# A two-layer MLP behind a gated scan: one reciprocal a step later, an operand rounded ahead of the squares, the last tile's copies and last square reordered

## What was changed

`x2_round` is issued before `squares` in its step instead of after it (ScalarE). The second of four quarter-tile reciprocals of the gate moves from the step `s == 1` to `s == 2` (VectorE). In the last tile, the copy of the tile before out of `y2` moves from the step of `squares(88)` into `squares(89)`, behind its relu. The last group's plain square is made before its rounded one, and into `p_sb` instead of over the relu.

```diff
--- before.py
+++ after.py
@@ -29,6 +29,7 @@
     HEAD = S - (TILES - 1) * TOK
     GROUPS = TILES * STEPS
     LAST = GROUPS - LAG_RELU
+    LAST_TILE = GROUPS - STEPS
     WQ = 4
     CQ = FC // WQ
     assert KD == 2 and STEPS == 8 and HEAD % 4 == 0 and FC * D == KD * FF
@@ -127,6 +128,10 @@
 
             return h2 if n < STEPS and n % 2 else h1
 
+        def square_of(m):
+
+            return p_sb[:, 0, :, :] if m == GROUPS - 1 else relu_sb[:, :, 0:wide(m)]
+
         def g1lo_wait(eng, n):
 
             if n < STEPS:
@@ -339,10 +344,16 @@
                 act.wait_ge(up2_done, m + 1)
                 g2_wait(act, m - 1)
                 act.activation(relu, h2[:, :, 0:tok], ACT.Relu).then_inc(relu_done, 1)
+                if m == LAST_TILE + 1:
+
+                    y_copy(TILES - 2)
                 act.wait_ge(relu_done, m + 1)
+                if m == GROUPS - 1:
+                    act.activation(square_of(m), relu, ACT.Square).then_inc(square_done, 1)
                 need(act, down2_done, m - 1)
                 act.activation(g2[0][:, m % 2, :, 0:tok], relu, ACT.Square).then_inc(g2hi_done, 1)
-                act.activation(relu, relu, ACT.Square).then_inc(square_done, 1)
+                if m < GROUPS - 1:
+                    act.activation(square_of(m), relu, ACT.Square).then_inc(square_done, 1)
 
             def linear_parts(n):
                 h = h1_of(n)[:, :, 0:wide(n)]
@@ -382,10 +393,10 @@
                     reciprocal(n - 1)
                 if n == GROUPS + 2:
                     x2_round(t - 1)
+                if s == 2 and 0 <= t - 1 < TILES - 1:
+                    x2_round(t - 1)
                 if layer1(n - LAG_RELU):
                     squares(n - LAG_RELU)
-                if s == 2 and 0 <= t - 1 < TILES - 1:
-                    x2_round(t - 1)
                 if layer1(n):
                     linear_parts(n)
                 if s == 7 and t + 1 < TILES:
@@ -398,7 +409,7 @@
                     exp_gate(1, 0)
                 if s == 1 and t + 1 < TILES:
                     exp_gate(t + 1, 1)
-                if s == 3 and 0 <= t - 2 < TILES - 1:
+                if s == 3 and 0 <= t - 2 < TILES - 2:
                     y_copy(t - 2)
                 if s == 4 and t + 1 < TILES:
                     affine_gate(t + 1, 0)
@@ -469,7 +480,7 @@
                 nc.vector.tensor_tensor(lo, p, r, ALU.mult).then_inc(g1lo_done, 1)
 
             def g2_rest(m):
-                act2, hi, lo = relu_sb[:, :, 0:wide(m)], g2[0][:, m % 2, :, 0:wide(m)], g2[1][:, m % 2, :, 0:wide(m)]
+                act2, hi, lo = square_of(m), g2[0][:, m % 2, :, 0:wide(m)], g2[1][:, m % 2, :, 0:wide(m)]
                 dve.wait_ge(down2_done, m - 1)
                 dve.wait_ge(g2hi_done, m + 1)
                 dve.wait_ge(square_done, m + 1)
@@ -507,8 +518,8 @@
                 if layer1(n - 1):
                     quotient(n - 1)
                 if t + 1 < TILES:
-                    if s in (0, 1, 3, 4):
-                        reciprocal_part(t + 1, (0, 1, 3, 4).index(s))
+                    if s in (0, 2, 3, 4):
+                        reciprocal_part(t + 1, (0, 2, 3, 4).index(s))
                     if s in (5, 6):
                         scan(t + 1, s - 5)
                     if s == 7:
```

## What the kernel has to compute

```python
def _attn_ref(x, f_logit, lower_bound):
    sig = 1.0 / (1.0 + np.exp(-f_logit))
    f = lower_bound + (1.0 - lower_bound) * sig
    for t in range(S):                      # S = 6080, D = 256
        h = f[:, t] * h + (1.0 - f[:, t]) * x[:, t]
        y[:, t] = h
    ...
def _moe_ref(x, w_in, w_out, a, b):         # w_in 256 x 2048, w_out 2048 x 256
    h = x @ w_in
    P = a[0] + a[1] * h + a[2] * h**2 + a[3] * h**3
    Q = 1.0 + np.abs(b[0]) * np.abs(h) + np.abs(b[1]) * h**2
    return (P / (Q + 1e-06)) @ w_out
def _moe2_ref(x, w_in, w_out):
    r = np.maximum(x @ w_in, 0.0)
    return (r * r) @ w_out
```

## Baseline

| | |
|---|---|
| median of 3 runs | 1124.93 us (1122.35 to 1128.16) |
| profiled execution: its time, its span | 1124.51 us, 1122.7 us |
| TensorE matmul busy | 1060.4 us, 94% |
| VectorE busy | 977.5 us, 87% |
| ScalarE busy | 886.5 us, 79% |
| GpSimd busy | 246.4 us, 22% |
| TensorE busy, 200 to 900 us | 99.6% of each 100 us |

### One profiled run, no edit

How to read it: one execution, slowest core, us unless ns; L and a number is a source line. 1 busy time by engine, 2 the same in 40 slices (tenths; PEclk the granted TensorE clock), 3 DMA queues, 4 the chain that set the end, 5 groups by cost and what they waited for, 6 DMA issues and landing times.

```text
span 1122.7 us, 12086 instructions
## 1 busy us (share of the span) xinstructions
PE 1060.4 (94%) x4608; PEld 876.0 (78%) x4608; DVE 977.5 (87%) x818; ACT 886.5 (79%) x894; POOL 246.4 (22%) x108
## 2 busy tenths in 40 slices
PE   3756999999999999999999999999999999999998
PEld 2545787888888888888888888888888888888876
DVE  7998899899899999899899989989989989878622
ACT  6766888878878888888888788888878887787654
POOL 1323332212122121212122121212122121212000
PEclk9888999999999999999999999999999999999999
DMA  9100000001000001001001000000000000000000
GB/s 319 51 19 19 1 17 22 17 10 29 20 9 29 20 10 29 1 20 38 1 20 35 4 19 20 19 19 19 20 20 19 19 20 1 1 19 1 1 19 19
DMA packets 16600, 27.83 MB, mean 25 GB/s; under 512 B 1184, under 2 KB 6048, under 8 KB 16544
## 3 DMA queue, kind: packets, MB, share of 16 engines
q1 hardware_dynamic: 15856, 25.80, 7.3%
q10 hardware_dynamic: 688, 1.28, 0.3%
HBM read 20.84 MB, written 6.23 MB: 24 GB/s over the span
## 4 chain that ended last, share of the span: by engine, by line
PE 70%; DVE 19%; issue 5%; ACT 5%; DMA 0%; DVEq 0%; ACTq 0%
PE h L216 36%; PE y L216 35%; DVE p_sb L451 3%; DVE lin_sb L448 3%; DVE g_hi L458 3%; DVE gate_sb L417 2%; DVE q_sb L460 2%; DVE p_sb L467 2%; DVE g_lo L469 2%; ACT q_sb L353 1%; ACT lin_sb L351 1%; ACT relu_sb L341 1%; DVE x_lo L441 1%; ACT relu_sb L345 1%; DVE relu_sb L464 0%
## 5 line engine op out<-in xcount | busy, mean ns | idle before, releaser
L550 POOL TENSOR_TENSOR g_lo<-relu_sb,g_hi 128x1024 fp32r<-128x1024 f32 (+1 forms) x85 | 203.4, 2393 | 717.1 <-ACT q_sb L353 697.7
L216 PE MATMUL h<-x_hi,win_hi 128*128 128x512 f32 (+1 forms) x768 | 302.5, 394 | 35.6 <-DVE x_lo L491 16.5
L216 PE MATMUL y<-g_hi,wout_hi 128*128 128x512 f32 (+1 forms) x768 | 302.6, 394 | 23.6 <-POOL g_lo L543 14.3
L216 PE MATMUL h<-x_lo,win_hi 128*128 128x512 f32 (+1 forms) x768 | 300.7, 392 | 0.0
L216 PE MATMUL y<-g_hi,wout_lo 128*128 128x512 f32 (+1 forms) x768 | 300.7, 391 | 0.0
L216 PE MATMUL y<-g_lo,wout_hi 128*128 128x512 f32 (+1 forms) x768 | 300.6, 391 | 0.0
L216 PE MATMUL h<-x_hi,win_lo 128*128 128x512 f32 (+1 forms) x768 | 300.2, 391 | 0.0
L341 ACT ACTIVATE relu_sb<-h 128x1024 f32<-128x1024 f32 (+1 forms) x96 | 97.8, 1019 | 166.2 <-PE h L216 151.9
L216 PEld LDWEIGHTS h<-x_hi,win_hi 128*128 128x128 f32 x768 | 146.7, 191 | 67.4 <-issue 21.7
L216 PEld LDWEIGHTS y<-g_hi,wout_hi 128*128 128x128 f32 x768 | 146.0, 190 | 60.5 <-issue 16.4
L448 DVE TENSOR_TENSOR lin_sb<-lin_sb,h 128x1024 f32<-128x1024 f32 (+1 forms) x96 | 115.8, 1206 | 77.0 <-ACT q_sb L353 76.9
(11 more groups left out here) (40 smaller groups left out, 957.0 us busy)
## 6 DMA issues: line engine op xcount, KB each, us to landing
gate_sb<-f_logit_dram SPq DMA_DIRECT2D x22, 256.0 KB, 2.6
hid_sb<-x_dram SPq DMA_DIRECT2D x11, 512.0 KB, 3.7
out_dram<-y_sb SPq DMA_DIRECT2D x10, 512.0 KB, 2.8
wout_raw<-moe_w_out_dram SPq DMA_DIRECT2D x8, 512.0 KB, 10.3
win_raw<-moe_w_in_dram SPq DMA_DIRECT2D x6, 512.0 KB, 9.3
win_raw<-moe_w_in_dram ACTq DMA_DIRECT2D x2, 512.0 KB, 6.9
out_dram<-y_sb SPq DMA_DIRECT2D x2, 256.0 KB, 2.0
hid_sb<-x_dram SPq DMA_DIRECT2D x1, 448.0 KB, 7.1
```

Source lines behind the costliest of these rows:

```text
L216: last = nc.tensor.matmul(dst, w[wi], m[mi], start=start and i == 0, stop=stop and i == 2)
L550: nc.gpsimd.tensor_tensor(lo, act2, hi.bitcast(F32), ALU.subtract).then_inc(g2lo_done, 1)
```

## A guess before measuring

The prediction took TensorE to bound the kernel, so only its waits could be won. Its terms, 1.75 + 4.4 + 2.0 + 1.2 + 0.8 = 10.2 us (about 0.9%), gave 1114.8 us, with a range of 1111 to 1120.5 us.

## On the chip

New time over old: 0.9867, so faster.

| | before | after |
|---|---|---|
| median | 1124.75 us (1122.35 to 1128.16, 4 runs) | 1110.27 us (1110.15 to 1110.56, 4 runs) |
| span of the profiled execution | 1122.7 us | 1108.7 us |

The ratio is 0.9867 (95% interval 0.9847 to 0.9886): faster by 14.5 us, 1.3%. That is on the forecast side, but just under the lower end of the forecast range, 1111 us, and 4.3 us past the forecast gain of 10.2 us. The runs of the kernel before are scattered, in groups near 1122.4, 1125 and 1128 us, and those of the changed kernel agree within 0.4 us. Against the fastest run of before the gain is 12.1 us.

The account below looks back on a forecast made before the run.

Parts of the forecast that it names:

- The waits that can be won: TensorE hardly stops in steady tiles; reachable waits: 7.2 us for x_lo, 2.0 us for last tile's relu, 0.8 us before last down product.
- The price of the nine later x_lo stops: TensorE's x_lo waits after the longest one: 7.2 - 2.8 = 4.4 us, all counted as gained.
- Which engine held those nine stops: ScalarE rounds x_hi (about 1 us) behind the squares; rounding first fits its 1.30 us idle time, winning all 4.4 us.
- The first x_lo wait: Longest x_lo wait, 2.8 us at 111; moving the reciprocal directly ahead of VectorE's subtraction one step back wins 1.75 us.
- That the later reciprocal adds no new wait: On VectorE, the reciprocal lands in a step where VectorE waits anyway, so no new wait is added.
- the wait at the relu: Last tile: the output copy stood ahead of a ready relu; putting the relu first takes away 2.0 us.
- the low clock behind it: Twelve matmuls behind the relu wait took 4.58 us against 2.72; two thirds of 1.86 us counted, 1.2 us.
- The last square: Before the last down product: a square into a free buffer removes a 1 us activation, covering the 0.8 us wait.
- The way in which the forecast could have ended slower: Later reciprocal delays VectorE's first tiles, TensorE stops longer and runs more at low clock: about 1129 us; slower by over 0.5%: 0.02.

## Looking back

### Why the kernel gained 14.5 us, and where the forecast of 10.2 us was short

The main cause is the second of the gate's four reciprocals, which the change makes one step later. In every steady tile VectorE made this reciprocal of 1.75 us directly ahead of the subtraction that gives x_lo, the low part of layer two's input, and TensorE stood still until that was done. With the reciprocal one step later as the only change, the kernel went from 1125.24 to 1115.75 us, 9.5 us beside the 14.5 of the whole change. In the two traces, which differ by 8.4 us, 6.7 us lie at the x_lo stops and what follows them (1.5 us up to 180 us and 5.2 us later), and 1.6 us come from a low clock in the last tile that this execution happened not to have. With everything but the move of the reciprocal, the kernel took 1120.48 us and kept all ten x_lo waits, 7.2 us, unchanged.

Point by point:

- **The waits that can be won.** The forecast took TensorE for the bound of the steady tiles, with three kinds of waits in reach. Right: nine of ten x_lo waits, the wait for the relu and the last one are gone, and from 200 to 900 us TensorE ran 3,091 matmuls instead of 3,069.
- **The price of the nine later x_lo stops, counted as 4.4 us from the list of waits.** This term failed by the most: it measured 7.1 us. With 7.1 in place of 4.4 us the forecast would have been 1112.1 us, inside its range. A stop that was listed with 0.42 us moved the next matmul back by 0.59 us and those after it by another 0.12 us. The list counts idle time from the end of the last matmul (0.39 us long), but matmuls in a stream start every 0.227 us, so 0.16 us of each stop is shown as busy. The Trainium skill, "TensorE: Matmul & The Clock Gate", section "Step-by-step: what each phase is for", says that in a stream the drain of one matmul overlaps the fill of the next, so that the spacing is shorter than a single matmul's latency. The rows agree: 0.39 us long, 0.227 us apart.
- **Which engine held those nine stops.** The forecast gave them to ScalarE's rounding behind the squares, with the reciprocal as a matter of the first wait alone. That attribution failed. In a steady tile the rounding had ended at 636.07 us, and the subtraction began at 636.70 us, right behind the reciprocal and without idle time. With the rounding moved and the reciprocal left, the nine waits stayed. That they went in the changed kernel is luck as far as the forecast goes, because the reciprocal had been moved for the first wait's sake. The rounding is worth something once the reciprocal is out of the way: with it put back behind the squares, the kernel took 1113.06 us, 2.8 us more than the changed kernel, of which 2.0 us are 0.22 to 0.24 us in each of nine tiles. No wait of TensorE is listed for that; it shows only in the starts of the matmuls.
- **The first x_lo wait, counted as 1.75 us.** About right, by luck in part. The wait shrank from 2.83 to 1.22 us, 1.6 us. Right behind it the matmuls of before still ran at the low clock (0.75 from 110 to 115 us) and those of after at the full one (1.00), another 1.6 us; then TensorE ran into a wait of 1.64 us for g_lo, which VectorE began only 1.0 us earlier than before (117.36 us against 118.39) while TensorE was 3.9 us ahead, and two later waits of 0.86 and 0.33 us went away; at last a stop of 2.25 us, the same in both traces, was followed by the low clock in the profile after and not in that of before, which took 1.7 us back. Net 1.5 us. With the reciprocal alone put back, a stop of 2.79 us stood there again with the full clock behind it (1.00 from 110 to 115 us), so the low clock isn't a sure part of the longer stop.
- **That the later reciprocal adds no new wait.** In the steady tiles it was right: the reciprocal at 640.51 us takes time in which VectorE waited before (2.05 us at 648.96). In the first tiles a wait of 1.64 us at 118.6 us is new. The reciprocal stands behind that g_lo in VectorE's queue, so it didn't cause this wait; the forecast left out that a TensorE that is ahead meets the next operand early.
- **The last tile, 2.0 us for the wait at the relu and 1.2 us for the low clock behind it.** The stop went as forecast: 2.2 and 1.7 us, with 0.3 us given back, since the squares now come behind the output copy. With the output copy and the last square as before and the rest of the change kept, the kernel took 1114.51 us, 4.2 us more. The low clock was weighed at two thirds, and two of the three traces with this stop have it: the kernel before (0.52) and the one just named (0.50), but not the one with the reciprocal alone (1.00). So the fall isn't a sure part of the stop, and what it brings depends on the run.
- **The last square, counted as 0.8 us.** Right, 0.95 us; the difference is again the part of a stop that the list doesn't show.
- **What the change doesn't explain.** 0.7 us of the 14.0 us between the two traces lie ahead of 95 us, 0.4 us of them before the first matmul. The matmul that started at 95.45 us before and at 94.74 us after started at 95.24, 95.25 and 95.61 us in the three other traces with the later reciprocal and at 95.64 us in the one without; so this is put down to differences between executions, not to the change. The way in which the forecast could have ended slower, a delay of VectorE in the first tiles, didn't show in the time. What parts the runs of the kernel before into groups some 3 us apart stays open: its one trace, at 1124.51 us, can't show it. The low clock behind single stops, 1.6 to 1.7 us each time, is a candidate that no run tests.

### What to carry to other kernels

A subtraction that started without idle time in front of it was held by its own engine's queue here, 0.6 us after the other engine's operand was ready. Before giving a wait to the other engine, compare the ends of both. To price a short stop of TensorE, take the distance between matmul starts over the usual one, not the listed idle time; here it was 0.7 us against 0.42, and a delay of 0.2 us a tile wasn't listed at all. Moving a job of 1.75 us to a step in which its engine waited 2.05 us took it off the path at no cost in the steady tiles.

### What the hardware did that was not expected

- The clock after a stop. The same stop of 2.0 us at the relu was followed by a granted clock of 0.52 and 0.50 (nine matmuls in 3 us, the level of 1.2 GHz) in two traces and of 1.00 (fifteen matmuls, 2.4 GHz) in a third. The stop of 2.25 us near 170 us was followed by the low clock in four of the six traces, that of the changed kernel among them, and not in the trace before; twelve matmuls took 4.17 and 2.82 us in these two. The order of the matmuls is the same in all traces. The Trainium skill, "TensorE: Matmul & The Clock Gate", section "What's actually happening", says that the number of matmuls that run at the low clock before it rises differs from run to run of one kernel. These traces agree in kind, though they are of different kernels: behind the relu the rise came in the eighth matmul in one and in the tenth in another. They show besides that the fall itself can stay away.
- Behind a short stop at the full granted clock the first matmul is shown 0.50 us long instead of 0.39, and its successor starts 0.34 us later instead of 0.23. This start-up price of about 0.1 us came with every such stop of matmuls of 512 columns, even where the matmul came only 0.05 us late and no wait was listed.
